# First MoE: two chunks of w1 meet the states in one step, in two banks of the outputs

**Trace summary.** One profiled execution on the slowest core, in us unless ns is written; L12 is line 12 of the kernel. 1 busy time (PEld: TensorE's weight loads), 2 busy tenths in 40 slices (PEclk: granted clock), 3 DMA queues, 4 the chain that ended last, 5 costly groups with the idle time before them and its releaser, 6 DMA issues.

```text
span 1609.4 us, 20505 instructions
## 1 busy us (share of the span) xinstructions
PE 1554.0 (97%) x7280; PEld 1254.0 (78%) x7281; DVE 632.9 (39%) x1013; ACT 516.6 (32%) x875; POOL 59.3 (4%) x81
## 2 busy tenths in 40 slices
PE   4999999999999999999999999999999986999996
PEld 3788868878877887788778878877888875888885
DVE  4464564335333433333343334333422235545221
ACT  4443352234223313322332233233312232534121
POOL 1000000000000000000000000000000001111110
PEclk8999999999999999999999999999999987999998
DMA  7710153134123403331242124122300233433110
GB/s 209 203 34 18 55 182 93 53 99 130 33 79 95 128 14 105 106 98 33 88 132 70 53 84 140 39 79 75 103 26 27 92 131 131 164 132 138 39 46 11
DMA packets 100340, 143.57 MB, mean 89 GB/s; under 512 B 20704, under 2 KB 53472, under 8 KB 100256
## 3 DMA queue, kind: packets, MB, share of 16 engines
q1 hardware_dynamic: 93728, 128.55, 25.1%
q0 software_dynamic: 4160, 12.85, 2.7%
q10 hardware_dynamic: 2368, 1.05, 0.3%
HBM read 98.88 MB, written 43.25 MB: 88 GB/s over the span
## 4 chain that ended last, share of the span: by engine, by line
PE 94%; DVE 2%; DMA 1%; ACT 1%; issue 1%; SPq 0%; ACTq 0%; POOL 0%; DVEq 0%; POOLq 0%
PE PS L859 15%; PE PS L860 14%; PE PS L861 14%; PE PS L845 7%; PE PS L847 7%; PE PS L846 7%; PE PS L629 3%; PE PS L1009 2%; PE PS L1032 2%; PE PS L1011 2%; PE PS L1033 2%; PE PS L1010 2%; PE PS L1034 2%; PE PS L1019 1%; PE PS L899 1%; PE PS L619 1%
## 5 line engine op out<-in xcount | busy, mean ns | idle before, releaser
L859 PE MATMUL PS<-w2h,hTh 128*128 128x512 f32 x1024 | 408.6, 399 | 0.0
L1496 DVE SCALAR_TENSOR_TENSOR hTl<-PS,hTh 128x512 fp32r<-128x512 f32 x256 | 177.0, 692 | 575.6 <-ACT hTh L1163 575.5
L860 PE MATMUL PS<-w2l,hTh 128*128 128x512 f32 x1024 | 399.7, 390 | 0.0
L861 PE MATMUL PS<-w2h,hTl 128*128 128x512 f32 x1024 | 399.4, 390 | 0.0
L1163 ACT ACTIVATE hTh<-PS 128x512 fp32r<-128x512 f32 x256 | 153.0, 598 | 673.8 <-PE PS L847 673.8
L859 PEld LDWEIGHTS PS<-w2h,hTh 128*128 128x128 f32 x1024 | 192.6, 188 | 58.6 <-DVE hTl L1496 18.9
L861 PEld LDWEIGHTS PS<-w2h,hTl 128*128 128x128 f32 x1024 | 192.5, 188 | 41.2
L860 PEld LDWEIGHTS PS<-w2l,hTh 128*128 128x128 f32 x1024 | 192.9, 188 | 37.3
L845 PE MATMUL PS<-aTh,swh 128*128 128x512 f32 x512 | 202.0, 395 | 7.8 <-DVE swl L1492 6.8
L846 PE MATMUL PS<-aTl,swh 128*128 128x512 f32 x512 | 200.1, 391 | 0.0
L847 PE MATMUL PS<-aTh,swl 128*128 128x512 f32 x512 | 200.1, 391 | 0.0
(11 more groups left out here) (227 smaller groups left out, 1584.6 us busy)
## 6 DMA issues: line engine op xcount, KB each, us to landing
sw_rows<-swout SPq DMA_DIRECT2D x124, 256.0 KB, 2.4
swraw<-sw_rows SPq DMA_DIRECT2D x496, 64.0 KB, 2.3
raw<-in_moe_w SPq DMA_DIRECT2D x10, 2048.0 KB, 8.6
w1raw<-in_moe_w SPq DMA_DIRECT2D x70, 256.0 KB, 3.3
w2raw<-in_moe_w SPq DMA_DIRECT2D x64, 256.0 KB, 2.7
x_rows<-acc SPq DMA_DIRECT2D x16, 256.0 KB, 2.8
x_in<-in_x POOLq DMA_DIRECT2D x12, 256.0 KB, 5.5
sw_rows<-first_out SPq DMA_DIRECT2D x4, 256.0 KB, 5.6
```

The costliest lines, as they stand in the source:

```text
L859: mm(PS[:, 4 + j, :], hTh[:, i % 2, ts], w2h[:, fc, :], start=(fc == 0), stop=False)
L860: mm(PS[:, 4 + j, :], hTh[:, i % 2, ts], w2l[:, fc, :], start=False, stop=False)
L861: last = mm(PS[:, 4 + j, :], hTl[:, i % 2, ts], w2h[:, fc, :], start=False, stop=(fc == CF - 1))
L1496: V.scalar_tensor_tensor(out=hTl[:, i % 2, :], in0=PS[:, 0, :], scalar=0.0, in1=hTh[:, i % 2, :].bitcast(F32), op0=ALU.max, op1=ALU.subtra ...
```

**Timings so far.**

- median of 3 runs: 1611.46 us (1610.44 to 1612.12)
- the profiled execution, its own time: 1611.17 us
- its span in the trace: 1609.4 us
- TensorE busy: 1554.0 us, 97%
- VectorE busy: 632.9 us, 39%
- ScalarE busy: 516.6 us, 32%
- matmuls of `states_w1` (L629) in the chain that ended last: 3% of the span

**Reference program.**

```python
def _attn_ref(x, state):          # x 4x8x512x64, state 4x8x32x64
    ...
    xread = np.matmul(a, state)   # rows of tokens: weights times states
    ...
    sread = np.matmul(a2, x)      # rows of states
    return np.concatenate([xread, sread], axis=2)

def _moe_ref(x, w_gate, w1, w2):  # x 2304x512, w1 8x512x1024, w2 8x1024x512
    ...                           # P: softmax, then 8 normalisations
    for e in range(E):
        h = np.maximum(x @ w1[e], 0.0)
        ye = h @ w2[e]
        out += P[:, e:e + 1] * ye
```

**Patch.** For experts 1 to 6 the 8 chunks for the next expert stand in pairs in the first step of each batch (steps 0, 8, 16, 24) instead of in 8 steps. In such a step both `rows_w1` come first, then the first chunk's `states_w1` into banks 4 and 5, the output banks of tiles 0 and 1, and then the second chunk's into banks 2 and 3. The outputs of that step are made in the order of tiles 2, 3, 0, 1, the last two behind the eviction of banks 4 and 5. ScalarE evicts one product of each chunk and VectorE the other. The two w1 splits stand in two different steps, two apart. The turns and the outputs of the state rows stand in other steps. Beside expert 0 the steps are as before.

```diff
--- before.py
+++ after.py
@@ -49,17 +49,24 @@
 
 
     def chunk_steps(e):
-        return [24, 25, 25, 26, 28, 28, 29, 30] if e == 0 else [11, 13, 15, 17, 20, 22, 24, 26]
+        return [24, 25, 25, 26, 28, 28, 29, 30] if e == 0 else [0, 0, 8, 8, 16, 16, 24, 24]
 
     def turn_steps(e):
-        return [27, 31] if e == 0 else [19, 28]
+        return [27, 31] if e == 0 else [15, 27]
 
     LOGITS_STEP = 18
     FIRST_CHUNK_STEPS = [18, 18, 19, 19, 20, 20, 21, 21]
     FIRST_TURN_STEPS = [20, 22]
 
     def states_out_steps(e):
-        return [23] * 8 if e == 0 else [2, 3, 4, 5, 6, 7, 8, 9]
+        if e == 0:
+            return [23] * 8
+        return [9, 9, 10, 11, 12, 12, 13, 13] if e + 1 < E else [2, 3, 4, 5, 6, 7, 8, 9]
+
+
+
+    def products_bank(m):
+        return 4 if m >= 6 * CD and m % 2 == 0 else 2
 
     def rows_bank(e, half):
         return 3 if e == 0 and half else 1
@@ -278,6 +285,17 @@
             e, ls = i // XS, i % XS
             first = [2 * CD + k for k in range(2 * CD) if e == 0 and FIRST_CHUNK_STEPS[k] == ls]
             return first + [4 * CD + e * 2 * CD + k for k in range(2 * CD) if e + 1 < E and chunk_steps(e)[k] == ls]
+
+        def splits_at(i):
+
+            e, ls = i // XS, i % XS
+            if e == 0:
+                ms = [m + 2 for m in chunks_at(i)]
+            elif ls % CF == 0:
+                ms = [m + 2 for m in chunks_at(i)[:1]]
+            else:
+                ms = [m + 2 for m in chunks_at(i - 2)[1:]] if ls % CF == 2 else []
+            return [m for m in ms if m < CHUNKS]
 
         def turn_at(i):
 
@@ -852,9 +870,12 @@
                 if i % XS < CF:
                     pe.wait_ge(w2_ready, e * CF + fc + 1)
                 pe.wait_ge(h_lo, i + 1)
-                for j in range(J):
+                after_products = e and chunks_at(i)
+                for j in (2, 3, 0, 1) if after_products else range(J):
                     if fc == 0 and i >= CF:
                         pe.wait_ge(acc_done, (i // CF - 1) * J + j + 1)
+                    if after_products and j < 2:
+                        pe.wait_ge(sw_out[j], chunks_at(i)[0] - 2 * CD + 1)
                     ts = slice(j * P, (j + 1) * P)
                     mm(PS[:, 4 + j, :], hTh[:, i % 2, ts], w2h[:, fc, :], start=(fc == 0), stop=False)
                     mm(PS[:, 4 + j, :], hTh[:, i % 2, ts], w2l[:, fc, :], start=False, stop=False)
@@ -869,6 +890,8 @@
 
                 pe.wait_ge(w2_ready, e * CF + fc + 1)
                 pe.wait_ge(sT_lo, 2 * e + 2)
+                if fc == 0 and 0 < e < E - 1:
+                    pe.wait_ge(s_relu, 2 * e + 3)
                 mm(PS[:, 1, :], sTh[:, fc, :], w2h[:, fc, :], start=(fc == 0), stop=False)
                 mm(PS[:, 1, :], sTh[:, fc, :], w2l[:, fc, :], start=False, stop=False)
                 last = mm(PS[:, 1, :], sTl[:, fc, :], w2h[:, fc, :], start=False, stop=(fc == CF - 1))
@@ -923,27 +946,37 @@
                     pe.wait_ge(w1_lo, m + 1)
                     if ce:
                         if c == 0 and half == 0:
-                            pe.wait_ge(ysum_added, ce)
+                            pe.wait_ge(ysum_added, 1)
+                            pe.wait_ge(sT_lo, 2 * ce)
                         if c == 0 and half == 1:
                             pe.wait_ge(sT_lo, 2 * ce + 1)
                         rows_w1(m, 1)
                         if m == 4 * CD:
-                            pe.wait_ge(sT_lo, 2)
                             pe.wait_ge(s_relu, 2)
-                        pe.wait_ge(sw_out[0], m - 2 * CD)
-                        pe.wait_ge(sw_out[1], m - 2 * CD)
-                        states_w1(m, 2)
+                        if e == 0:
+                            pe.wait_ge(sw_out[0], m - 2 * CD)
+                            pe.wait_ge(sw_out[1], m - 2 * CD)
+                            states_w1(m, 2)
                     else:
                         if c == 0:
                             pe.wait_ge(lgT_ready, B + 1)
                             pe.wait_ge(sr_lo, B)
                         rows_w1(m, rows_bank(0, half))
+                if e and chunks_at(i):
+                    first, second = chunks_at(i)
+                    pe.wait_ge(acc_done, (i // CF - 1) * J + 2)
+                    states_w1(first, 4)
+                    pe.wait_ge(sw_out[0], first - 2 * CD)
+                    pe.wait_ge(sw_out[1], first - 2 * CD)
+                    states_w1(second, 2)
                 k = turn_at(i)
                 if k is not None:
                     if k == 0:
                         pe.wait_ge(lg1_max, 1)
                     if k == 1:
                         pe.wait_ge(sT_lo, 1)
+                    if k % 2 == 0 and e:
+                        pe.wait_ge(ysum_added, e + 1)
                     turn(k)
                 if i == 0:
                     pe.wait_ge(sw_out[0], 6)
@@ -1315,16 +1348,17 @@
                 for m in chunks_at(i):
                     ce, half, c = chunk_of(m)
                     if ce:
-                        keep_sw(m - 2 * CD, 0, 2)
-                        keep_sw(m - 2 * CD, 1, 3)
+                        bank = products_bank(m)
+                        keep_sw(m - 2 * CD, 0, bank)
+                        if e == 0:
+                            keep_sw(m - 2 * CD, 1, bank + 1)
                     if c == CD - 1:
                         relu_rows(2 * ce + half)
                 k = turn_at(i)
                 if k is not None:
                     high_rows(k)
-                for m in chunks_at(i):
-                    if m + 2 < CHUNKS:
-                        high_w1(m + 2)
+                for m in splits_at(i):
+                    high_w1(m)
                 k = w2_at(i)
                 if k is not None:
                     if k >= CF and ls < XS - 1:
@@ -1653,8 +1687,10 @@
                 if k is not None:
                     low_rows(k)
                 for m in chunks_at(i):
-                    if m + 2 < CHUNKS:
-                        low_w1(m + 2)
+                    if e:
+                        keep_sw(m - 2 * CD, products_bank(m) + 1)
+                for m in splits_at(i):
+                    low_w1(m)
                 attention_beside(i)
                 if i in SCALE_AT:
                     scale_tile(SCALE_AT[i])
```

**Predicted.** The prediction took TensorE's own stream to set the end through the first MoE. 24 visits fewer to 64-row operands at 0.43 us each take 10.3 us off 1611.5, giving 1601.2 us, range 1599.5 to 1604.0.

**Effect.** The edit saved 0.6% of the run time.

The changed kernel takes 1597.88 us (median of 7 runs, 1595.52 to 1602.29), the kernel before 1610.43 us (7 runs, 1605.55 to 1612.12) in the same comparison. The ratio is 0.994, 95% interval 0.9924 to 0.9957: between 6.9 and 12.2 us less. The quotient of the two medians, 0.9922, lies just outside that interval, because the times of either kernel stand in two groups some 5 us apart (before 1605.6 to 1607.5 and 1610.4 to 1612.1, after 1595.5 to 1597.9 and 1600.3 to 1602.3) and one median falls into its upper group, the other into its lower; group against group the difference is 9.7 us. The profiled execution took 1600.34 us, its span is 1598.6 us.

What follows compares the result with a forecast made beforehand.

Steps and rivals of the forecast that it cites:

- TensorE sets the end there: First MoE, 200 us from 600: TensorE busy for 200.00 at full clock, VectorE and ScalarE with 72 and 63 us.
- A visit loses 0.43 us: Experts 1 to 6, 128-row to 64-row operands and back: six steps take 1.79 us, where plain pace gives 1.36.
- The loss belongs to the change of height and not to the chunk: Experts 1 to 6: the price is paid per visit to 64-row operands, so two chunks in one pay 0.43 us once.
- each chunk's first pair: Milder rival on the 64-row pairs: loss comes with each chunk, nothing moves, 1611 us; within 0.2% had chance 0.05.
- The new waits cost nothing: Outputs of tiles 0 and 1 wait for banks 4 and 5; over 2 us of work in between leaves 1 us margin.
- The strongest way to the other side: Late evictions behind splits and sums stall each of 24 visits by 1 us: 1625 us; slower by over 0.2% had 0.03.
- The size of the sum: Experts 1 to 6: 24 fewer visits at 0.43 us take 10.3 us off 1611.5, giving 1601.2.

**Why the prediction was right.**

The main cause of the gain: TensorE, which sets the end throughout the first MoE, loses 0.42 us each time it goes from 128-row to 64-row operands and back, and the change halves these visits for experts 1 to 6, from 48 to 24. The stretch between the first hidden layers of expert 1 and expert 7 went from 908.54 to 898.37 us, 10.17 us or 24 x 0.424, and the whole kernel from 1610.43 to 1597.88 us (ratio 0.994, 0.9924 to 0.9957).

- *TensorE sets the end there.* Right: from 600 to 800 us it is busy for 200.00 both before and after, at granted clock 1.00, from 240 to 1145 us for 905.00 of 905.00, and in the stretch no wait of TensorE is recorded in either trace. What the change did to the other engines (VectorE 30 us more work over the kernel, ScalarE 23 less) cost nothing.
- *A visit loses 0.43 us, read from the starts of the matmuls.* Right: it is 0.32 us in, 0.33 behind the first pair, 0.33 out and 0.33 behind that, in place of 0.23 each. With two chunks in one visit the loss is 0.44 for both. With the two chunks in one step and everything else of the change kept, but with the 128-row matmuls of the second between them, the stretch was back at 908.22 us.
- *The loss belongs to the change of height and not to the chunk.* The forecast took this as likelier; had the loss belonged to each chunk's first pair, nothing would have moved. Adding 24 single pairs of 64-row matmuls on other operands (states against w2, with no recorded wait) lengthened the stretch by 15.13 us, adding 24 single 128-row matmuls in the same places by 5.44 us. Beside this stands the Trainium skill, whose page "TensorEngine Tiling (Array Packing)", section "Tiling Modes", says that changing the tiling mode, not just the tile, drains TensorE. The traces agree: the ways in and out are slower, while the pairs, whose two matmuls stand on the two halves of the array, follow one another at 0.23 to 0.24 us. Their going over from banks 4 and 5 to 2 and 3 costs nothing either (0.23). There and back it is 0.40 to 0.44 us here. What TensorE does in that time the traces show only in part: in the plain stream the load of a matmul's weights starts about 0.22 us ahead of it, and at a change of height the first load starts no earlier than its matmul, after 0.35 us without a load.
- *The new waits cost nothing: 1 us of margin for the evictions of the borrowed output banks.* Right, and 1.43 us in the trace: bank 4 was free at 632.77 and the output of tile 0, which needs it, began at 634.20. The forecast took 0.6 us for an eviction, ScalarE's, which is the one that tile 0 waits for; VectorE's of bank 5 takes 0.69, and tile 1 has 2.03 us to spare.
- *The strongest way to the other side, late evictions that stall each visit by 1 us.* It did not come; the evictions began as soon as the pairs were done. A stall of that size comes from an eviction's own length where the borrowed banks are missing: with both chunks in banks 2 and 3 each visit cost 1.20 us more, 21.8 us of it recorded as waiting for VectorE's eviction, and the kernel took 1627.51 us, slower than before (ratio 1.0107, 1.0079 to 1.0136). The page "TensorEngine Tiling (Array Packing)" of the Trainium skill, section "Performance Considerations", says that tiling speeds up TensorE but not the evacuation of PSUM. The trace agrees: the six 64-row matmuls of a chunk, in pairs, take the 0.7 us of three full ones, and ScalarE's eviction of a 64-row product takes the same 0.60 us as that of the hidden layer's 128-row product; VectorE's takes 0.69 us.
- *The size of the sum, 10.3 us off 1611.5, or 1601.2.* The stretch gave 10.17. The measured ratio of 0.994 on the 1611.46 us from which the forecast started is 1601.8 us. The median itself, 1597.88 us, lies 3.3 us under the forecast and 1.6 us under its range of 1599.5 to 1604.0: the range holds for the ratio and not for the bare median. One kernel's times spread over 7 us, and the median of before fell among its longer times, that of after among its shorter ones. Between the two traces the parts outside the stretch moved by +1.02 and -1.65 us, with no edit that acts there, and the granted clock differs there. From 20 to 55 us it was 0.76 before and 0.71 after, against 0.80 in the four traces of the experiments, which enter the stretch 3.0 to 4.5 us earlier. Behind the stretch it stood at 0.50 (1.2 GHz) from 1314.2 to 1348.2 us before and from 1307.7 to 1338.2 after, 3.5 us less. At half speed 3.5 us cost 1.75, about what that part is shorter; this is an estimate, and no run tests it. Within the stretch the clock was 1.00 in both. Why it differs from run to run outside stays open.

**What to carry to other kernels.**

In a stream that sets the end, where matmuls on half the array's rows stand among full-height ones, count the visits and not the matmuls: the way in and out costs nearly as much as two plain matmuls (0.42 us against 0.45), and work for the same height that can be put side by side pays it once. Read the cost from the starts of neighbouring matmuls, since their durations overlap and a busy share of 100% hides it. Side by side needs a free output bank for each piece: where the second piece waits for the eviction of the first, compare the wait with the visit that is saved; here it was 1.20 against 0.42 us.

**What was not expected of the hardware.**

The price of a visit hardly depends on how long it is: 0.40 us with one pair of matmuls, 0.43 with three, 0.44 with six. The matmul behind the first one of the new height is late as well (0.33 us in place of 0.23), on the way in and on the way out, so half of the price lies one instruction behind the change; only the way out of a single pair differs, with 0.42 us in one step. After a wait of 0.9 us within the 64-row operands, the three pairs and the step to the output took 0.89 us in place of 0.79.
